# An opening and two orders rearranged in a fused attention and mixture kernel

### What does this kernel compute?

```python
for t in range(S):
    y[:, :, t] = r_t @ (state + (u * k_t) outer v_t)
    state = w[:, None] * state + k_t outer v_t
```

### What does the change do?

- `dec_s` and the pads move on VectorE from inside step 0 to ahead of `rt(0)`; `kt(0)` moves from GpSimd to VectorE, behind `rt(0)`. GpSimd waits for it before it goes on with `kt(1)`.
- On TensorE `decay_by_token` goes ahead of the first `score`, and 8 more products of the identity (`keep_warm(8, 2)`, into an unread PSUM bank) go behind it.
- ScalarE's `load_second_half` moves from the end of a step to its head.
- At the end of the attention the own term of step 23 gets a place of its own in PSUM (the bank of the state update, which is done by then), so that `own_by_channel` of step 23 can go first and `own_by_token` ahead of `by_token` of step 22; ScalarE takes it ahead of `y`, VectorE does the own term of 23 ahead of x of 22.
- In the soft mixture VectorE does `low_of_c(2)` ahead of the second half of the hidden rows instead of behind it.

```diff
@@ gpsimd
             pool.wait_ge(padded, 1)
             pool.wait_ge(tables, 1)
-            decayed_k(0)
+            pool.wait_ge(kt_ready, 1)
             chunks(pool, step)
@@ vector, step
                 if n == 0:
-                    dve.wait_ge(tables, 1)
-                    dec_sv = ...
-                    dve.tensor_tensor(dec_sv, dec_k[:], bcast(w128[:], 2, C), ALU.mult).then_inc(dec_s_ready, 1)
-                    for s in range(B):
-                        dve.memset(state[s][:, PAIRS * D:SW], 0.0)
-                        last = dve.memset(vn[s][:, DM:VW], 0.0)
-                    last.then_inc(vn_padded, 1)
                     dve.wait_ge(masks, 4)
@@ vector, ahead of the steps
+            dve.wait_ge(tables, 1)
+            dec_sv = ...
+            dve.tensor_tensor(dec_sv, dec_k[:], bcast(w128[:], 2, C), ALU.mult).then_inc(dec_s_ready, 1)
+            for s in range(B):
+                dve.memset(state[s][:, PAIRS * D:SW], 0.0)
+                last = dve.memset(vn[s][:, DM:VW], 0.0)
+            last.then_inc(vn_padded, 1)
             decayed_r(0)
+            dve.tensor_tensor(kt[0][:], k_raw[0], dec_k[:], ALU.mult).then_inc(kt_ready, 1)
             chunks(dve, step)
@@ vector, behind the steps
             own_step(NCHUNK - 1, B - 2, end - 2)
+            own_step(NCHUNK - 1, B - 1, end - 1, last_dn_ps)
             x_step(NCHUNK - 1, B - 2, end - 2)
-            own_step(NCHUNK - 1, B - 1, end - 1)
             x_step(NCHUNK - 1, B - 1, end - 1, 2)
@@ vector, soft mixture
             low_of_c(1)
+            low_of_c(2)
             take_h1t(1)
-            low_of_c(2)
@@ scalar, step
                 looped = c > 0
+                if NRAW <= c * B + b + AHEAD_RAW < NCHUNK * B:
+                    load_second_half(c * B + b + AHEAD_RAW)
                 if three := back(c, b, 3):
                     take_xt(*three, looped)
...
-                if NRAW <= c * B + b + AHEAD_RAW < NCHUNK * B:
-                    load_second_half(c * B + b + AHEAD_RAW)
@@ scalar, behind the steps
+            take_dt(last, B - 1, end - 1, last_dt_ps)
             take_y(last, B - 1, end - 1, True)
-            take_dt(last, B - 1, end - 1)
@@ tensor, own_by_channel
                 if n == 0:
                     pe.wait_ge(u_in, 32)
+                elif to is dt_ps:
+                    pe.wait_ge(dv_ready, n)
                 else:
-                    pe.wait_ge(dv_ready, n)
+                    pe.wait_ge(state_ready, KVN)
@@ tensor, step
+                if one is None:
+                    decay_by_token()
                 score(c, b, c * B + b)
                 if one is None:
-                    decay_by_token()
+                    keep_warm(KEEP, YT)
@@ tensor, behind the steps
+            own_by_channel(NCHUNK - 1, B - 1, end - 1, last_dt_ps)
             from_state(NCHUNK - 1, B - 1, end - 1)
             from_scores(NCHUNK - 1, B - 1, end - 1)
-            own_by_channel(NCHUNK - 1, B - 1, end - 1)
+            own_by_token(NCHUNK - 1, B - 1, end - 1, to=last_dn_ps)
             by_token(NCHUNK - 1, B - 2, end - 2)
-            own_by_token(NCHUNK - 1, B - 1, end - 1)
             by_token(NCHUNK - 1, B - 1, end - 1, 2)
...
-            pe.wait_ge(state_ready, KVN)
             by_channel(NCHUNK - 1, B - 1, end - 1, 0)
```

More of the change, by code:

```diff
@@ L53, in build @@
     U_COUNT, U_FIRST, U_HIDDEN, U_QUARTER, U_EXP = 10, 16, 20, 22, 10
-    RL_REP = 12
+    RL_REP, KEEP = 12, 8
     U_EARLY, RL_EARLY, RL_EVERY = 5, 10, 3
@@ L290, in build @@
         dn_ps = bank[DG][:, 2 * P:3 * P]
+        last_dt_ps, last_dn_ps = bank[KV][:, P:2 * P], bank[KV][:, 2 * P:3 * P]
         scores = ps[:, 0:2, :].rearrange("p a n -> p (a n)")
@@ L679, in state_step, with own_step @@
                 last.then_inc(state_ready, 1)
-            def own_step(c, b, n):
+            def own_step(c, b, n, at=dn_ps):
                 dve.wait_ge(dn_done, n + 1)
                 dve.wait_ge(v_in[b], 16 * (c + 1))
-                own = dn_ps.rearrange("p (q m) -> p q m", m=UW)[:, :, 0:HALVES]
+                own = at.rearrange("p (q m) -> p q m", m=UW)[:, :, 0:HALVES]
                 dve.tensor_tensor(x[:, tile_of(c, b), 0:DM].rearrange("p (q h d) -> p q h d", h=HALVES, d=D),
@@ L717, in step @@
                 if n == 0:
-                    dve.wait_ge(tables, 1)
-                    dec_sv = dec_s[:].rearrange("p h c -> p (h c)")[:, 0:PAIRS * C].rearrange("p (q c) -> p q c", q=PAIRS)
-                    dve.tensor_tensor(dec_sv, dec_k[:], bcast(w128[:], 2, C), ALU.mult).then_inc(dec_s_ready, 1)
-                    for s in range(B):
-                        dve.memset(state[s][:, PAIRS * D:SW], 0.0)
-                        last = dve.memset(vn[s][:, DM:VW], 0.0)
-                    last.then_inc(vn_padded, 1)
                     dve.wait_ge(masks, 4)
@@ L740, in top_of @@
                 return dve.tensor_reduce(stat[:, c:c + 1], lt[:, c], AX, ALU.max)
+            dve.wait_ge(tables, 1)
+            dec_sv = dec_s[:].rearrange("p h c -> p (h c)")[:, 0:PAIRS * C].rearrange("p (q c) -> p q c", q=PAIRS)
+            dve.tensor_tensor(dec_sv, dec_k[:], bcast(w128[:], 2, C), ALU.mult).then_inc(dec_s_ready, 1)
[3 more added lines that the diff above has]
+            last.then_inc(vn_padded, 1)
             decayed_r(0)
+            dve.tensor_tensor(kt[0][:], k_raw[0], dec_k[:], ALU.mult).then_inc(kt_ready, 1)
             chunks(dve, step)
@@ L962, in take_xt, with take_dt @@
                 act.activation(xt[b][:].rearrange("p k c -> p (k c)"), bank[at][:, 0:KD * C], ACT.Copy).then_inc(xt_ready, 1)
-            def take_dt(c, b, n):
+            def take_dt(c, b, n, at=dt_ps):
                 act.wait_ge(dt_done, n + 1)
@@ L968, in take_dt @@
                     act.wait_ge(dn_done, n)
-                act.activation(dt[:], dt_ps, ACT.Copy).then_inc(dt_ready, 1)
+                act.activation(dt[:], at, ACT.Copy).then_inc(dt_ready, 1)
             def take_lt(c):
@@ L1191, in from_state, with own_by_channel @@
                 last.then_inc(rt_done, 1)
-            def own_by_channel(c, b, n):
+            def own_by_channel(c, b, n, to=dt_ps):
                 pe.wait_ge(rk_ready, n + 1)
@@ L1197, in own_by_channel, with own_by_token @@
                     pe.wait_ge(u_in, 32)
+                elif to is dt_ps:
+                    pe.wait_ge(dv_ready, n)
                 else:
-                    pe.wait_ge(dv_ready, n)
+                    pe.wait_ge(state_ready, KVN)
                 for q in range(PAIRS):
-                    last = pe.matmul(dt_ps[UW * q:UW * (q + 1)], u_pair[:, q, :], rk[:, q, :], start=True, stop=True,
+                    last = pe.matmul(to[UW * q:UW * (q + 1)], u_pair[:, q, :], rk[:, q, :], start=True, stop=True,
                                      skip_group_check=True)
                 last.then_inc(dt_done, 1)
-            def own_by_token(c, b, n, logits_of=None):
+            def own_by_token(c, b, n, logits_of=None, to=dn_ps):
                 pe.wait_ge(dt_ready, n + 1)
@@ L1209, in own_by_token @@
                     pe.wait_ge(lt_ready, logits_of + 1)
-                pe.transpose(dn_ps, dt[:], ident[:]).then_inc(dn_done, 1)
+                pe.transpose(to, dt[:], ident[:]).then_inc(dn_done, 1)
             def from_scores(c, b, n):
```

### Where does the old version spend its time?

One profiled execution on the slowest core, in us unless ns is written; L12 is line 12 of the kernel. 1 busy time (PEld: TensorE's weight loads), 2 busy tenths in 40 slices (PEclk: granted clock), 3 DMA queues, 4 the chain that ended last, 5 costly groups with the idle time before them and its releaser, 6 DMA issues.

```text
span 307.4 us, 8762 instructions
## 1 busy us (share of the span) xinstructions
PE 292.5 (95%) x3214; PEld 242.7 (79%) x3215; DVE 182.9 (60%) x410; ACT 85.8 (28%) x181; POOL 62.4 (20%) x104
## 2 busy tenths in 40 slices
PE   7699999999999999999989999999999999999993
PEld 7588787788888777644644877999999999899992
DVE  4779989989989797446232686443252433525232
ACT  1023232222223132513211776221322222222220
POOL 1666644466445330200000010000000000000000
PEclk9879999999999999999999999999999999999999
DMA  6998899898879979999999349902020020200202
GB/s 166 261 217 264 255 232 265 237 268 259 217 215 281 288 219 412 393 427 426 425 348 366 134 168 378 373 9 102 0 102 0 0 102 0 102 0 0 102 0 102
DMA packets 31312, 62.39 MB, mean 203 GB/s; under 512 B 4912, under 2 KB 22960, under 8 KB 30256
## 3 DMA queue, kind: packets, MB, share of 16 engines
q1 hardware_dynamic: 27824, 56.70, 55.9%
q10 hardware_dynamic: 3456, 5.25, 6.5%
HBM read 52.49 MB, written 9.44 MB: 201 GB/s over the span
## 4 chain that ended last, share of the span: by engine, by line
PE 88%; DVE 5%; issue 2%; DMA 2%; SPq 1%; ACT 1%; DVEq 0%
PE ps L1495 12%; PE ps L1496 11%; PE ps L1497 11%; PE ps L1225 8%; PE ps L1169 8%; PE ps L1248 4%; PE ps L1189 4%; PE ps L1506 4%; PE ps L1374 3%; PE ps L1393 3%; PE ps L1256 3%; PE ps L1237 3%; PE ps L1201 3%; DMA raw<-rT 2%; PE ps L1473 2%
## 5 line engine op out<-in xcount | busy, mean ns | idle before, releaser
L887 DVE SCALAR_TENSOR_TENSOR h_lo<-ps,h_hi 128x512 fp32r<-128x512 f32 x48 | 32.7, 690 | 65.0 <-ACT h_hi L1078 65.0
L1495 PE MATMUL ps<-w_hi,h_hi 128*128 128x384 f32 x192 | 65.5, 341 | 1.0 <-issue 0.5
L1496 PE MATMUL ps<-w_lo,h_hi 128*128 128x384 f32 x192 | 64.5, 336 | 0.0
L1497 PE MATMUL ps<-w_hi,h_lo 128*128 128x384 f32 x192 | 64.3, 335 | 0.0
L1078 ACT ACTIVATE h_hi<-ps 128x512 fp32r<-128x512 f32 x48 | 28.2, 599 | 80.5 <-PE ps L1506 74.5
L594 POOL TENSOR_TENSOR kt<-raw,dec_k 128x512 f32<-128x512 f32 x24 | 32.9, 1372 | 52.7 <-DMA raw<-rT 52.6
L1495 PEld LDWEIGHTS ps<-w_hi,h_hi 128*128 128x128 f32 x192 | 36.0, 188 | 5.3 <-issue 3.5
L1496 PEld LDWEIGHTS ps<-w_lo,h_hi 128*128 128x128 f32 x192 | 36.0, 188 | 1.3
L1497 PEld LDWEIGHTS ps<-w_hi,h_lo 128*128 128x128 f32 x192 | 36.0, 188 | 0.0
L1169 PE MATMUL ps<-rt,kt 48*128 48x128 f32 x384 | 29.1, 293 | 1.9 <-POOL kt L594 1.1
L731 DVE TENSOR_TENSOR at<-ps,mask 128x1024 f32<-128x1024 f32 x24 | 29.2, 1215 | 0.8 <-PE ps L1169 0.8
(11 more groups left out here) (187 smaller groups left out, 372.3 us busy)
## 6 DMA issues: line engine op xcount, KB each, us to landing
w_first<-w1a SPq DMA_DIRECT2D x8, 768.0 KB, 6.6
w_first<-w2a SPq DMA_DIRECT2D x8, 768.0 KB, 7.2
a_slot<-w1a SPq DMA_DIRECT2D x4, 1536.0 KB, 14.3
x_slot<-w2a SPq DMA_DIRECT2D x3, 1536.0 KB, 13.1
out<-x SPq DMA_DIRECT2D x1, 4608.0 KB, 15.2
out<-x SPq DMA_DIRECT2D x24, 192.0 KB, 1.9
kn<-k_nat SPq DMA_DIRECT2D x20, 192.0 KB, 4.9
vn<-v_nat SPq DMA_DIRECT2D x20, 192.0 KB, 5.8
```

The lines of the kernel that those rows point to most:

```text
L887: dve.scalar_tensor_tensor(out=h_lo[f % HB][:], in0=bank[4 + f % HB], scalar=0.0, in1=h_hi[f % HB][:].bitcast(F32), op0=ALU.max, op1=ALU.s ...
L1495: pe.matmul(bank[t][:, 0:DM], hh, w2_hi[:, f, :], start=(f == 0), stop=False)
L1496: pe.matmul(bank[t][:, 0:DM], hh, w2_lo[:, f, :], start=False, stop=False)
L1497: last = pe.matmul(bank[t][:, 0:DM], hl, w2_hi[:, f, :], start=False, stop=(f == FT - 1))
```

### What were the times without the change?

| | us |
|---|---|
| median of 3 runs | 310.39 |
| the three runs | 310.39, 307.48, 310.54 |
| the profiled execution | 309.16 |
| its span in the profile | 307.4 |
| TensorE busy in the span | 292.5 (95%) |
| VectorE busy | 182.9 (60%) |
| ScalarE busy | 85.8 (28%) |
| GpSimd busy | 62.4 (20%) |

### Faster or slower?

The kernel now needs 1.0% less time.

The changed kernel takes 305.76 us (median; 305.2 to 307.98), the kernel before 310.47 beside it (307.48 to 311.25). The ratio of the two is 0.9898, with a 95% interval of 0.9856 to 0.994: 1.0% faster. The two medians alone would give 0.985, outside that interval: the four executions of the kernel before were high ones here (its later medians are 308.75 to 309.00), so I hold to the recorded ratio. The forecast was 306.4, with a range of 305.0 to 309.2. Some executions of any kernel here run as a whole more than 1.5% slower than its others, and the medians and ratios from here on leave those out.

A forecast was written before the change was run, and what follows sets the result against it. TensorE was taken as the bound (88% of the span), at half clock for some 6.8 us in the opening. Gains of 1.7 + 0.5 + 0.75 = 2.95 us off 309.16 gave 306.2; predicted 306.4, range 305.0 to 309.2.

The forecast's parts named there:

- The sum: Whole kernel: 1.7 (opening) + 0.5 (end of attention) + 0.75 (soft mixture) = 2.95 us off the profiled 309.16.
- rivals a and c: Opening: (a) clock up throughout, 305.2 to 307.0, chance 0.5; (c) clock falls all the same, 307.5 to 309.2, chance 0.23.
- a new gap of 1.6 us: Opening: TensorE idle from 15.0 to 16.7, as score(2) waits for the masking of step 1.
- `dec_s` and the first scores: Opening: dec_s takes 0.69 instead of 1.75, score(0) starts at 9.2, eight products take 1.33, score(1) starts at 11.8.
- The opening, 1.7: Opening: earlier start and held clock gain 1.7 us, with a range from 0.8 to 2.2.
- TensorE's upper end of 2.2: Opening: gain that TensorE's own list would allow, score(3) at 20.6 against 22.82.
- VectorE's chain of 1.4: Opening: VectorE saves its wait of 1.42 for the state update; masking of step 2 ends 1.4 earlier or a bit more.
- ScalarE's loads, taken as 0: Attention steps: loads issued at the head cost nothing, covered by ScalarE's 2.7 us idle ahead of take_xt.
- Rival (d): Attention steps: ScalarE's loads at the head hold up what TensorE waits for, costing 4.0 to reach 310.2; chance 0.06.
- rival b: Opening: earlier half loads collide with loads under way, data of steps 2 and 3 up to 0.7 later, 306.9; chance 0.18.
- The later orders, 1.25: End of attention 0.5 (own term moved into idle time) and soft mixture 0.75 (low part of group 2 made earlier).
- No wait next: Soft mixture: h1t is ready about 160.2 while TensorE is at group 4 until 161.1, so no new wait.

The follow-up runs named there:

- a_nofill: The changed kernel without the eight warming products behind the first scores; median 306.41 us, ratio 0.991 to the kernel before.
- b_opening: The kernel before with VectorE's new opening and the transposes ahead of the first scores, without products, earlier loads or later orders; 307.65 us, ratio 0.9968.
- a_again: The changed kernel run again with no edit, as base of the others; median 305.46 us, ratio 0.9892 to the kernel before.
- a_loads_end: The changed kernel with ScalarE's half loads back at the end of a step; median 304.63 us, ratio 0.988 to the kernel before.
- b_filler: The kernel before with nothing moved and 16 products of the identity added in TensorE's idle stretches of the opening; median 308.88 us, ratio 1.002.
- a_old_orders: The changed kernel with both later orders (end of attention, soft mixture) undone; median 305.93 us, ratio 0.9894 to the kernel before.
- b_filler_w1late: The kernel before with 16 products in the opening's idle stretches and the first experts' weight loads started later; median 308.39 us, ratio 0.9985.
- a_le_w1late: The changed kernel with ScalarE's half loads back at a step's end and the first experts' weight loads later; median 304.64 us, ratio 0.9858.
- a_w1late: The changed kernel with the first experts' weight loads started later; median 306.02 us, ratio 0.9885 to the kernel before.
- b_w1late: The kernel before with only the first experts' weight loads started later; median 308.45 us, ratio 0.9986.
- b_orders: The kernel before with the two later orders alone (end of attention, soft mixture); median 308.29 us, ratio 0.9986.
- b_loads_head: The kernel before with ScalarE's half loads alone moved to the head of a step; median 309.3 us, ratio 1.004.

### Why was the prediction right, step by step?

- **The time.** 306.4 forecast, 305.76 measured. The sum was 2.95 us of the profiled 309.16, which is 0.95%; measured were 1.02%. Two errors of opposite sign lie behind it: the opening and the orders gave more than the sum had, the loads took back what was counted as nothing. The base was a choice too. Taken from the median on record, 310.39, the same sum gives 307.4; that the low execution was the better base was argued by the clock, and the record bears this out: of the 30 executions of the kernel before, the five with a mean clock of 0.992 or more are the five fastest (306.06 to 307.57, the others 307.72 to 310.61). They fell for less long; that the lowest had no fall at all isn't shown.
- **The clock (rivals a and c).** Right for the changed kernel. In all eight profiles with the products the clock is 1.00 from 12 to 20 us; in all six without it falls to 0.50, though not in every execution (a_nofill, b_opening above). The danger that I saw in a new gap of 1.6 us from 15.0 to 16.7 never came, by luck: 0.55 of it went because data of step 2 landed at 14.25 and not at 14.80, and the rest because `score(1)` came 1.16 later than forecast, so that step 1 ended only at about 16.2, when the masking was done. `score(2)` followed at 16.22 without a gap. So the rival's case was not tested, only avoided. (The start of the fall before, 12.65, comes out of the 0.70 in the earlier trace rows as 12.70; nothing hangs on it.)
- **`dec_s` and the first scores.** `dec_s` at 0.69: right. `score(0)` at 9.2 and `score(1)` at 11.8 were 9.89 and 12.96. For the first the tables' 0.95 us is enough. The second shows a price that was off: the eight products are 16 records and take 2.05 at 10.98, where I had 1.33. They end at 13.03, masking already at 12.39, so they hold `score(1)` up by 0.6. Hardly anything of it is left behind: `score(2)` at 16.22 has to come after the masking of step 1, which stands behind `rt(2)` and so behind the landing at 14.25, and ends at about 16.1.
- **The opening, 1.7.** It gave 2.75 at the scores of step 3 and 2.05 at those of step 7 (1.93 in a_again). With ScalarE's loads at the end it is 2.85 (41.26 - 38.41, a_loads_end). So this term was too small by about 1.1, with one profile of each: the scores of step 7 stand at 40.77, 41.26 and 41.63 in the three profiles with the old opening and the loads at the end. TensorE's upper end of 2.2 was nearer than VectorE's chain of 1.4, and even that was passed.
- **ScalarE's loads, taken as 0.** This is the term that failed. I looked for a cost at `take_xt` and found it covered, which was right: ScalarE's waits ahead of `take_xt` are 32.0 us over 12 in a_loads_end and 32.4 over 12 in a_again, so nothing there was used up. The cost comes with early data: GpSimd then starts ahead of VectorE, whose instruction ends only behind GpSimd's. The whole is 0.8 to 1.06 us over steps 3 to 7, of which waits of TensorE for VectorE are 0.6 on average (0.78 in a_again); the rest is stalls marked issue and small gaps that no row names. Rival (d) had the sign but put it on ScalarE and at 4.0; its mechanism is absent. The text named the wish to have data of step 4 by 18 us as a merit; the reverse was the case.
- **Data collide (rival b).** `rt(2)` at 14.25 is not later than 14.80, nor in any of the six profiles with loads at the head (13.71 to 14.73). No sign of it.
- **The later orders, 1.25.** They give 1.5. The end of the attention was put at 0.5 and is 0.55 (last logits 9.60 after the scores of step 23, 10.15 before). The soft mixture was put at 0.75 and is 0.86 (from the first second layer to the next 7.54, 8.40 before): the stall of 0.78 in the earlier trace rows and a little behind it. "No wait next" was right: TensorE goes from L1356 to L1398 without one.
- **The parts don't add by time.** Ratios of single parts on the kernel before: opening 0.9968, products 1.002, loads 1.004, orders 0.9986, in sum about 1.001; together they give 0.989. By the pieces that nothing scatters they come nearer: at step 7 the opening gives 1.87, the products 0.98 and the loads lose 1.44, and the orders give 1.53 behind step 23, in sum 2.9 against 3.55 in a_again (1.93 and 1.62). So in these profiles the gains are there at step 7, and what is lost again is lost between steps 7 and 23, where the stalls lie. That b_filler's earlier scores bring nothing by time has no cause shown: both profiles with its products on the kernel before are of its longest executions.

By a_again's profile the three cuts close the account: 1.93 earlier at step 7, 0.35 lost between steps 7 and 23 (78.52 against 78.17), 1.62 won behind: 3.20 us, the difference of the spans (307.4 and 304.2).

### What carries over to other kernels?

An earlier transfer may cost even when no one waits for its issue: ask which engine its landing lets go first, and whether that one then holds up the engine on the path. Where the profile shows a low clock behind short waits of TensorE, a few products without use inside a wait that is there anyway are cheap, but they are worth only what the next limit leaves. Cut the span at fixed instructions and compare the pieces: here the orders' 1.5 us came out the same in every pair of profiles, while times of whole runs showed 0.5. The pieces near the start scatter more, by about 0.4 us at step 7, and take several profiles.

### What did the runs show of the hardware?

**A stall with no releaser.** In most executions TensorE stops once or twice in the middle of a run of products, idle marked "issue". Of 0.3 us and more there are, in the attention: 0.81 us at 29.00 and 1.78 at 64.59 (after), 0.82 at 86.19 (a_again), 0.82 at 85.53 (a_old_orders), 0.45 at 39.01 (a_nofill), 1.44 at 66.05 (b_opening), 0.47 at 51.05 and 1.77 at 87.25 (b_filler), 0.67 at 85.47 (b_filler_w1late), 2.27 at 99.34 (a_le_w1late), 0.65 at 93.26 and 0.64 at 101.23 (a_w1late), 0.62 at 101.82 (b_w1late), 0.34 at 102.76 (before); a_loads_end, b_orders and b_loads_head have none. The halves of a load issued together, the rival of a_again, are not its cause: three of the four longest come with ScalarE's loads at the end of the step. It differs between two executions of the same kernel (after, a_again), but the places come back: a_again and a_old_orders stop behind the same record of L1229, a_w1late and a_le_w1late behind the same of L1271 (0.64 and 2.27 us), before and b_w1late in front of the same of L1201 and L1202. So something in TensorE's own list seems to mark the place and something else to set the length. What it waits for stays open; none of the runs aimed at it.

**The clock after gaps.** Each of the four stalls of 1.44 us and more was followed by a stretch at 0.50: about 66.6 to 70.0 (after), 68.1 to 71.5 (b_opening), 90.9 to 94.3 (b_filler), 102.4 to 105.8 (a_le_w1late). It began while TensorE was at work again, 0.3 to 1.9 us behind the stall. None of the stalls of 0.82 us and less was. In the changed kernel this doubled the price, 3.6 us for a stall of 1.78. In the opening the clock fell before though the longest gap in front was 1.12 us, in a_nofill inside a gap of 1.50, and in b_opening 1.4 us behind one of 1.49, amid products without a gap. In the profiles with the products no gap of TensorE near the first scores was over 0.72 us, and it didn't fall.

**Landings move by themselves.** In the fourteen profiles `rt(2)` starts between 13.69 and 14.80, and the table `dec_k` between 6.34 and 7.51. The prediction worked from one profile that had the earliest table and the latest data of all. A single start time in the first 15 us is good to about 1 us only.
